# A third PSUM bank for the transposes of an attention, and transposes one score tile later

### What does this kernel compute?

```python
# q, k, v: (4, 8, 576, 64)
scores = scale * q @ k.T
cum = cumsum(maximum(s, 0))
bias = -(cum[..., :, None] - cum[..., None, :])
scores = where(causal, -1e9, scores + minimum(bias, 0.0))
attn = exp(scores - max(scores)); attn /= sum(attn) + 1e-9
x = attn @ v                                  # (4, 576, 512) after the heads are joined
u = x + (x.T @ U @ V).T                       # U: 576 x 32, V: 32 x 576
x = u + maximum(u @ w_ch1, 0) @ w_ch2         # 512 -> 2048 -> 512
w = softmax of the two highest of x @ w_gate  # four experts
for e in range(4):
    a = causal softmax(scale * (x @ wq[e]) @ (x @ wk[e]).T)
    out += w[e] * (a @ (x @ wv[e]) @ wo[e])   # where e is one of the two
```

### What does the change do?

The transposes stand three score tiles behind their scores, in three banks: by their place in a head they go to `ptp[0]`, `ptp[1]`, the first bank of `O`, `ptp[0]`, `ptp[1]`. Each place waits for the tile that used its bank before (`PT_BACK`). The first 64 query rows of each head get columns of their own in the first bank of `O`, 448 to 511 and 384 to 447, and VectorE scales them by head, so that the scaling is three operations. The value products, the scaling and the broadcast of the factors (`RB`) come one tile later.

```diff
-        LAG = 2
+        LAG = 3
-        PV_STEPS = {(1, 3): (0,), (1, 4): (1,), (2, 0): (2,), (2, 1): (3, 4)}
-        SCALE_STEP = 2
+        PV_STEPS = {(1, 4): (0,), (2, 0): (1,), (2, 1): (2,), (2, 2): (3, 4)}
+        SCALE_STEP = 3
+        PT_AT = [ptp[0], ptp[1], O[:, 0, 0:448], ptp[0], ptp[1]]
+        PT_BACK = [2, 2, 5, 3, 3]
+        FIRST_AT = [448, 384]
...
-            SEQ_A += [a[0], n[0], a[1], n[1], a[2], n[2], a[3], n[3], a[4], ("RB", 1 - u)]
-            SEQ_A += [b[0], n[4], b[1], n[5], b[2], b[3], b[4]]
+            SEQ_A += [a[0], n[0], a[1], n[1], a[2], n[2], a[3], n[3], a[4], b[0], ("RB", 1 - u)]
+            SEQ_A += [n[4], b[1], n[5], b[2], b[3], b[4]]
...
-        SEQ_C = [a[0], K[1][0], a[1], K[1][1], a[2], Q[1][0], a[3], Q[1][1], a[4], ("RB", 1)] + b
-        SEQ_C += [V[0], c[0], OUT[0], V[1], c[1], V[2], c[2], OUT[1], c[3], OUT[2], c[4], ("RB", 0)]
-        SEQ_C += [d_[0], V[3], OUT[3], d_[1], OUT[4], V[4], d_[2]] + K[0] + [d_[3]] + Q[0] + [d_[4]]
+        SEQ_C = [a[0], K[1][0], a[1], K[1][1], a[2], Q[1][0], a[3], Q[1][1], a[4], b[0], ("RB", 1)] + b[1:]
+        SEQ_C += [V[0], c[0], OUT[0], V[1], c[1], V[2], c[2], OUT[1], c[3], OUT[2], c[4], d_[0], ("RB", 0)]
+        SEQ_C += [V[3], OUT[3], d_[1], OUT[4], V[4], d_[2]] + K[0] + [d_[3]] + Q[0] + [d_[4]]
...
-            if exists(d, m - LAG - 2):
-                pe.wait_ge(ph.pt_lo, at(m - LAG - 1, 20, d))
+            back = PT_BACK[n % NT]
+            if exists(d, m - LAG - back):
+                pe.wait_ge(ph.pt_lo, at(m - LAG - back + 1, 20, d))
...
-                last = pe.transpose(ptp[n % 2][:, j * w:(j + 1) * w], Pb[i][0:w, j * P:(j + 1) * P],
+                last = pe.transpose(PT_AT[n % NT][:, j * w:(j + 1) * w], Pb[i][0:w, j * P:(j + 1) * P],
...
-                    dst = O[:, b, 512 + lo_ - hi:512] if b == 0 else O[:, b, lo_ - lo:hi - lo]
+                    dst = O[:, b, FIRST_AT[h]:FIRST_AT[h] + TAIL] if b == 0 else O[:, b, lo_ - lo:hi - lo]
...
-                    last = product(pe, dst, (Vhi[u][:, j, h, :], Vlo[u][:, j, h, :]), p, h == 0 and j == 0,
-                                   h == 1 and final)
+                    last = product(pe, dst, (Vhi[u][:, j, h, :], Vlo[u][:, j, h, :]), p,
+                                   (b == 0 or h == 0) and j == 0, (b == 0 or h == 1) and final)
...
-            rows = O[:, :, :].rearrange("p b n -> p (b n)")[:, 512 - TAIL:512 - TAIL + S]
-            dve.tensor_tensor(dst, rows, norm[:, :], ALU.mult).then_inc(ph.o_done, 1)
+            dve.tensor_tensor(dst(slice(0, P), TAIL, S), O[:, 1, :], norm[:, TAIL:S], ALU.mult)
+            for h in range(2):
+                rows = slice(h * D, (h + 1) * D)
+                last = dve.tensor_tensor(dst(rows, 0, TAIL), O[rows, 0, FIRST_AT[h]:FIRST_AT[h] + TAIL], norm[rows, 0:TAIL],
+                                         ALU.mult)
+            last.then_inc(ph.o_done, 1)
```

### What did one profiled run look like?

One profiled execution on the slowest core, in us unless ns is written; L12 is line 12 of the kernel. 1 busy time (PEld: TensorE's weight loads), 2 busy tenths in 40 slices (PEclk: granted clock), 3 DMA queues, 4 the chain that ended last, 5 costly groups with the idle time before them and its releaser, 6 DMA issues.

```text
span 1061.6 us, 20037 instructions
## 1 busy us (share of the span) xinstructions
PE 992.3 (93%) x6812; PEld 903.2 (85%) x6812; DVE 485.1 (46%) x1322; ACT 446.4 (42%) x1154; POOL 152.9 (14%) x145
## 2 busy tenths in 40 slices
PE   7999999999988999999999999999878889889896
PEld 4787787878776899999999999999877878778785
DVE  5666666666657752211211221211255564655642
ACT  5666666666655451111111111111236555464552
POOL 4323324242320000000000000000132011020000
PEclk8999999999999999999999999999977989889888
DMA  8544443444300253000000000000000001111111
GB/s 201 125 106 118 111 122 92 116 102 111 90 12 27 88 164 81 2 1 1 1 2 0 0 0 0 0 0 0 0 23 23 23 23 41 27 32 36 44 41 49
DMA packets 90530, 54.08 MB, mean 51 GB/s; under 512 B 67280, under 2 KB 75472, under 8 KB 90480
## 3 DMA queue, kind: packets, MB, share of 16 engines
q1 hardware_dynamic: 89280, 53.13, 19.5%
q10 hardware_dynamic: 1200, 0.30, 0.1%
HBM read 34.46 MB, written 4.79 MB: 37 GB/s over the span
## 4 chain that ended last, share of the span: by engine, by line
PE 85%; DVE 5%; issue 5%; ACT 2%; POOL 1%; DMA 1%; SPq 0%; DVEq 0%; POOLq 0%; ACTq 0%
PE slot L744 10%; PE slot L746 10%; PE slot L745 10%; PE ptp L788 7%; PE ptp L744 7%; PE ptp L745 7%; PE ptp L746 7%; PE slot L768 5%; PE O L744 4%; PE O L745 4%; PE O L746 4%; PE slot L769 4%; PE slot L873 3%; PE slot L839 2%; DMA KX<-QK 1%
## 5 line engine op out<-in xcount | busy, mean ns | idle before, releaser
L1094 ACT ACTIVATE Pb<-biased,row_min 64x576 f32<-64x576 f32 (+4 forms) x240 | 145.3, 605 | 161.6 <-DVE row_min L1359 159.7
L1538 DVE SCALAR_TENSOR_TENSOR hlo<-ptp,hhi 128x288 fp32r<-128x288 f32 x128 | 58.5, 457 | 283.7 <-ACT hhi L1237 283.5
L1237 ACT ACTIVATE hhi<-ptp 128x288 fp32r<-128x288 f32 x128 | 52.6, 411 | 315.7 <-PE ptp L746 315.7
L744 PE MATMUL slot<-hhi,w2hi 128*128 128x288 f32 x512 | 151.0, 295 | 0.5 <-DVE hlo L1538 0.5
L744 PE MATMUL ptp<-uhi,w1hi 128*128 128x288 f32 x512 | 151.4, 296 | 0.0
L745 PE MATMUL ptp<-ulo,w1hi 128*128 128x288 f32 x512 | 151.2, 295 | 0.0
L746 PE MATMUL slot<-hhi,w2lo 128*128 128x288 f32 x512 | 150.7, 294 | 0.0
L745 PE MATMUL slot<-hlo,w2hi 128*128 128x288 f32 x512 | 150.6, 294 | 0.0
L746 PE MATMUL ptp<-uhi,w1lo 128*128 128x288 f32 x512 | 150.5, 294 | 0.0
L788 PE MATMUL ptp<-identf,Pb 128*128 128x128 f32 (+1 forms) x720 | 116.8, 272 | 22.1 <-issue 19.7
L1359 DVE CUSTOM_DVE_ANT_0 biased<-slot,ncum 64x576 f32<-64x576 f32 (+4 forms) x160 | 86.5, 541 | 106.1 <-PE slot L772 88.0
(11 more groups left out here) (163 smaller groups left out, 1888.3 us busy)
## 6 DMA issues: line engine op xcount, KB each, us to landing
KX<-QK SPq DMA_DIRECT2D x48, 288.0 KB, 4.0
ncum<-neg_cum SPq DMA_DIRECT2D x32, 288.0 KB, 3.9
qkn<-in_q SPq DMA_DIRECT2D x32, 128.0 KB, 2.9
vn<-in_v SPq DMA_DIRECT2D x32, 128.0 KB, 3.9
w1raw<-in_moe_w_ch SPq DMA_DIRECT2D x16, 256.0 KB, 2.7
w2raw<-in_moe_w_ch SPq DMA_DIRECT2D x16, 256.0 KB, 2.9
out<-osb SPq DMA_DIRECT2D x16, 256.0 KB, 2.0
qkn<-in_k SPq DMA_DIRECT2D x30, 128.0 KB, 2.5
```

Of the source, the lines that this page charges most:

```text
L744: pe.matmul(out_ap, a[0], b[0], start=first, stop=False)
L1094: act.activation(Pb[i][0:w, 0:n], biased[0:w, m % 2, 0:n], ACT.Exp, bias=row_min[0:w, m % 10:m % 10 + 1], scale=-1.0, accum_out=row_sum[u] ...
L1237: act.activation(hhi[f % 2][:, :], hidden_bank(f), ACT.Relu).then_inc(h_hi, 1)
L1538: dve.scalar_tensor_tensor(out=hlo[f % 2][:, :], in0=hidden_bank(f), scalar=0.0, in1=hhi[f % 2][:, :], op0=ALU.max, op1=ALU.subtract).then ...
```

### How fast was the old version?

| what | value |
| --- | --- |
| median of three runs | 1058.1 us |
| profiled execution, its own time | 1063.74 us |
| its span in the profile | 1061.6 us |
| TensorE busy | 992.3 us (93%) |
| VectorE busy | 485.1 us (46%) |
| ScalarE busy | 446.4 us (42%) |
| GpSimd busy | 152.9 us (14%) |
| chain that ended last: TensorE's share | 85% |

### Did it help?

The edit cost 1.1% of the run time.

With the change the kernel takes 1072.79 us (median of four runs, 1071.93 to 1074.42), against 1060.31 us (1058.07 to 1063.31) for the kernel before in the same comparison. The ratio is 1.0113, with a 95% interval from 1.0078 to 1.0148: about 12 us slower.

A forecast was written before the change was run, and what follows sets the result against it. TensorE was taken to bound the kernel in both attention stages. 8.5 us of bank waits gained, less 2 us for longer stage ends and 2.5 us for QK waits, gave 4 us gained: 1054 us, range 1046 to 1062.

The forecast's parts named there:

- the sum: Whole kernel: 8.5 - 2 - 2.5 = 4 us gained.
- 1 us at each stage's end: End of each attention stage: one more tile after the last scores costs about 1 us for each.
- 2.5 us in the second attention: Before the next body's first scores: moved value products no longer cover TensorE's 9.4 us QK wait, costing 2.5 us.
- Half of the bank waits gone, 8.5 us: Both attention stages: half of TensorE's 17.0 us idle before the transposes goes, 8.5 us gained.
- Scaling in three operations is off the bound: Attention stages: VectorE scales in three operations in place of one, off the bound; no cost in the sum.
- the doubling of them as the way to a slower kernel: Second attention: QK waits double, 9.4 us more, only 3 us of bank waits go: about 1065 us; slower 0.16.

### Why was the prediction wrong?

**The main cause.** The forecast was 1054 us, a gain of 4 us; measured were 1072.79 us, against 1060.31 us for the kernel before. The change ends the value products of a head one score tile later. In the first attention GpSimd splits the next values into a high and a low part, and it may overwrite the value buffers only when those products have ended. Behind this split in its program stands the cut: the high and low parts of the next pair's q and k, which TensorE transposes before it can make scores of them. So the cut comes late, TensorE waits 17.6 us for it in 12 waits of about 1.46 us (0.5 us in the kernel before), and the first attention ends 11.7 us later (333.1 against 321.4 us). With the cut put ahead of the split, the changed kernel takes 1054.58 us against 1061.93 us for the kernel before on that chip; the same order in the kernel before moves it by nothing that can be measured (ratio 0.9987, 0.9958 to 1.0015). With the value products alone put later in the kernel before, it takes 1092.13 us, and with the cut first as well 1058.62 us, against 1062.66 us for the kernel before on the chip of these two. So the loss is there with the later products, and is gone when the cut no longer waits for them.

**The step that failed: the sum had no term for who else waits for the value products.** The prediction priced the later products in two places only: 1 us at each stage's end, and 2.5 us in the second attention, where they no longer cover a wait for q and k. For the body of the first attention it had no cost, and GpSimd, which waits there for the products' end to overwrite a buffer, is not in it. GpSimd is busy for only 14% of the span; but it and TensorE form a ring with no slack: GpSimd's split and cut, then TensorE's work from the cut to the end of the products, which lets the next split start. GpSimd's part is 6.58 us a pair, and in the kernel before TensorE took the cut 0.15 us after its end. An added tile on TensorE's side of the ring can't be hidden: a pair of heads at the full clock went from 18.55 to 19.60 us. With the cut put first in the kernel before, a pair at the full clock takes 18.22 us, so the ring was a bound there already. The timeline of the kernel before had the sign of it (start, us, engine, line, operation, and in brackets the idle time before it and what ended it):

```profile
199.71 2.95 POOL L615 TENSOR_TENSOR cut<-qkn,cut 128x1280 fp32r<-128x1280 f32 x1
...
202.78 0.42 PEld L873 LDWEIGHTS slot<-identf,cut 128*128 128x128 f32 x4 [0.34 <-issue]
```

The cut ended at 202.66 us (199.71 plus 2.95), and TensorE's transposes of it began at 202.78 us, after idle time that was named only "issue"; at the next pair's cut, 221.39 us, the row names it (0.16 us). The Trainium skill's page "Perfetto Trace Analysis", in "Optimization Strategy", says to look, at each gap of the engine in question, for the semaphore it waits on and the instruction that updates it. The trace agrees: this was a 0.34 us gap whose row named no releaser, and the program names the semaphore, the one that the cut sets.

**Half of the bank waits gone, 8.5 us: right in one stage only.** These are TensorE's waits before it transposes into a bank that VectorE still reads. In the first attention they fell from 7.7 to 3.8 us, half as forecast, and by the way that was forecast: the wait of the second place of a head, whose bank was used two tiles before, stays (0.26 us at 245.31 us, 0.10 us after the subtraction that started at 244.65 us and took 0.56 us). In the second attention they stayed (9.3 and 10.1 us). The term was 3.1 us and not 8.5.

**Scaling in three operations is off the bound: wrong, but hidden in this kernel.** VectorE's 748 ns became 680 and twice 216 ns, and TensorE's next value products wait for the last of them. In the kernel before, this split alone made the time longer by a ratio of 1.0099 (1.0067 to 1.0131). How is not shown: a pair at the full clock takes 18.55 us with it and without it, and the timed runs had a lower mean granted clock (0.946 to 0.958 against 0.956 to 0.969). In the changed kernel these waits (4.9 us in the first attention) fall while GpSimd still works on the cut (0.38 us at 246.31 us; the cut ends at 250.32 us), so they are hidden in the wait for it; with the cut put first they come out as 5.7 us. They are not all due to the three operations: in the kernel before with only the products and the scaling later and the cut first, where the scaling is one operation, TensorE waits 4.5 us for the scaling.

**2.5 us more of waits for QK in the second attention, and the doubling of them as the way to a slower kernel: neither was seen.** QK holds the q and k that the scores multiply. The scores there wait 12.6 us for QK and its exchanged copy, against 12.3 us before, of which 2.9 us then had no named releaser. The second attention even took 291.1 us against 295.4 us; the mean granted clock from 766 us on was 0.90 against 0.88, and how much of the 4.3 us that is was not tried. The 1 us for a longer tail of each stage was not measured by itself.

**Why repair of the cause gives 18 us back, more than the 11.7 us of loss.** With the cut put first the changed kernel is 18.2 us below the change as it was (1054.58 and 1072.79 us, measured on different occasions). The first attention ends at 317.7 us, 15.4 us earlier than with the change; a pair at the full clock takes 17.97 us, below the 18.55 us of the kernel before and the 18.22 us of the kernel before with the cut first. So the cut no longer bounds the pair, and what the change wins elsewhere shows, 0.25 us a pair against the same order without the change. Part of that is lost again with the clock. Two pairs that follow each other in the change with the cut first (stretch in us, its length, busy us with instruction counts of TensorE, its weight loads, VectorE, ScalarE and GpSimd, TensorE's granted clock, DMA share, GB/s):

```profile
158.71:176.68 17.97, 17.33 (x129) 14.46 (x129) 12.72 (x41) 12.07 (x35) 6.39 (x6) 1.00 0.49 115
176.68:196.27 19.59, 18.95 (x129) 15.84 (x129) 12.65 (x41) 12.06 (x35) 6.38 (x6) 0.91 0.44 105
```

In the second one the clock was at its lower level, 1.2 GHz, for a stretch, and the pair took 1.62 us more; between 101 and 271 us five pairs of nine were that long. The changed kernel itself, with its pause of 1.46 us in every pair, was granted 1.00 from 80 to 315 us.

### What carries over to other kernels?

Before work is moved later, list every semaphore that it sets and every engine that waits for it, for buffers as well as for data; then follow the ring from there back to the bounding engine and see how much slack its last step has in the trace. An engine at 14% can set the pace if its work lies in series with the bounding engine, and a consumer that starts 0.15 us after its producer's end is the sign of it. In an in-order program put what the bounding engine needs next ahead of what must wait for an old buffer: here that change of order costs nothing that could be measured, and turns a loss of 1.1% into a gain of 0.5%.

### What did the runs show of the hardware?

GpSimd took nearly twice VectorE's time for the same subtraction of two SBUF tensors. These are rows of the kernel before, durations in ns (least, median, greatest):

```profile
L736 POOL TENSOR_TENSOR x2lo<-xT,x2hi x9: 1408/1411/1431, 809.0 to 941.7; 128x576 fp32r<-128x576 f32 x9
L1576 DVE TENSOR_TENSOR x2lo<-xT,x2hi x7: 749/752/951, 767.4 to 943.7; 128x576 fp32r<-128x576 f32 x7
```

That is 1411 against 752 ns. The Trainium skill's page "GPSIMD Engine Reference", in "Engine selection", puts two-input elementwise work on GpSimd at about twice VectorE's time; the trace agrees, with 1.88. The cut's second instruction, 2.95 us for 128x1280, is of this kind and the longest piece of GpSimd's part of the ring.

The second point is the clock. With TensorE's gaps filled, its granted clock was lower: 1.00 in the pairs of the changed kernel, busy 17.50 of 19.60 us, and 0.91 in every second pair or so of the change with the cut first, whose pair at the full clock was busy for 17.33 of 17.97 us. In the change with the products ended earlier the clock fell in every pair from 180 us on, after pairs busy for 17.76 of 19.00 us; in the kernel before with late products and the cut first, pairs busy for 17.91 of 18.70 us kept 1.00. What decides between the two levels these runs do not show.
